# The running state of three head groups in one accumulator bank, updated once a chunk by VectorE and faded on GpSimd

## The chip, the cores and the metric

The kernel runs on one core of a Trainium2 chip. The metric is the device time in microseconds (us) of one execution. The kernel before took 490.86 us (median of three runs, 487.56 to 493.79). TensorE is called PE here, VectorE DVE, ScalarE ACT, GpSimd POOL, and the queue that issues all DMAs SP.

## What is computed

A recurrence over 768 time steps for 4 batches of 8 heads (head size 40) feeds two matrix products with ReLU between them over the time axis ("token mixing") and two over the 320 channels ("channel mixing"). The recurrence:

```
for t in range(S):
    m_new = np.maximum(f_gate[:, :, t] + m, i_gate[:, :, t])
    f_stab = np.exp(f_gate[:, :, t] + m - m_new)
    i_stab = np.exp(i_gate[:, :, t] - m_new)
    m = m_new
    C = f_stab[:, :, None, None] * C + i_stab[:, :, None, None] * np.einsum('bhd,bhe->bhde', vt, kt)
    n = f_stab[:, :, None] * n + i_stab[:, :, None] * kt
    h_tilde = np.einsum('bhde,bhe->bhd', C, qt)
    nq = np.einsum('bhd,bhd->bh', n, qt)[:, :, None]
    y[:, :, t] = sigmoid(o_gate) * h_tilde / np.maximum(np.abs(nq), 1.0)
```

Then, for each batch with x the 768 x 320 output: u = x + (relu(x^T W1) W2)^T and out = u + relu(u Wc1) Wc2.

## The kernel before

**Chunks.** Time is cut into six chunks (c) of 128 steps. Inside a chunk the recurrence is a masked product of queries and keys; what comes from earlier chunks is a product of the queries with a running state, one 40 x 41 matrix per head (the 41st column carries n). The eight heads lie in three groups of 3, 3 and 2 (g), so a step is m = 3c + g, 18 steps a batch, and a group's state is a tile of 120 partitions by 123 columns of which only the diagonal 40 x 41 blocks count. The state `st` has two buffers; chunk c reads buffer c % 2 and builds the other.

**One step of attention.** PE computes the scores of step m (L892), then the chunk's contribution to the state of step m-1 into the bank `pN` (`step_state`, L906), then the values of step m - lag (`step_values`): the product with the state (L930) and the products with the weighted scores (L939 in batch 0, L949 later). The lag is 1 in batch 0 and 2 in the other batches. DVE multiplies the scores by their decay (L710), then runs `state` for step m-1, then the rounding remainder of the scores (`p_low`, L719, not in batch 0), and, once a chunk, the normalisation of the finished output (`values`, L760 to L771) and its remainder (`x_low`, L777).

**The state before.** For each group DVE masks the block sums out of `pN` into `stn` (L740), fades the old state by `dec` (L746) and adds the two (L749); for chunk 0 one masking copy (L736) is the whole of it. All groups write the same columns 0 to 122 of `pN`, so PE waits before each L906 until DVE has read the group before (`n_read`). `step_values` of group g waits for that group's addition alone (`st_added`).

**POOL.** For each chunk POOL weighs the values of the chunk (`vw`, L477, which PE needs for L906), scales the queries by the decay (`scale_q`, L463, which PE needs for L930) and masks the decay of the next chunk (`mask`, L455, which ACT needs for its exponentials, L541). From batch 1 on it also computes rounding remainders between them (`rest`, L444, and L488, L493).

**Stages.** The attention of batch 0 runs by itself, with loads of its inputs and of the weights on the DMA queue. Each later batch's attention is laid into the mixing layers of the batch before it: steps 0 and 1 in token mixing, and one step in each of the 24 slots of channel mixing after that (slot s carries step s + 2). In a slot PE computes a tile of the hidden layer (L1044 to L1049), the attention step, and the projection of the slot before (L972); ACT and DVE split the hidden tile into two parts (L637, L834). The mixing of the last batch has no attention beside it. In the first batch ACT and DVE also split the weights as they arrive (L514, L700).

**The DMA queue.** SP issues the loads in a written order: for chunk c the keys and queries, the decays `gb` (L306, after `y_mm` of chunk c-2), keys and values `kv` (L319, after `n_mm` and `y_mm`), the decays for the queries `gq` (L330) and the queries `qd` (L333, after `q_scaled`), with the weight loads between them (L343 to L347, each after `w_lo` of the piece two before it).

## Time and profile before

| | |
|---|---|
| median of three runs | 490.86 us (487.56 to 493.79) |
| the profiled execution's own span | 483.8 us |
| PE matmul busy | 452.6 us (94% of the span) |
| DVE busy | 283.3 us (59%), 660 instructions |
| ACT busy | 227.9 us (47%) |
| POOL busy | 158.7 us (33%), 212 instructions |
| chain of work that ended last | PE 72%, ACT 8%, DMA 8%, DVE 6%, issue 4% |

Busy shares are averages over stages with different limits, so the stage is what to look at. A wait in the list of waits is the idle time of one engine just before an instruction, put down to whatever released it last. The chain that ended last goes back from the last instruction, at each step to what released it; only work that lies on it can move the end.

### The profile page before, as it was taken

How to read it: one execution, taken by the hardware profiler on the slowest of the kernel's cores; microseconds unless marked ns; L12 is line 12 of the kernel's file. 1: busy time of each engine (PE TensorE's matmuls, PEld its weight loads, DVE VectorE, ACT ScalarE, POOL GpSimd, SP SyncE). 2: the span in 40 equal slices, each digit the busy share in tenths (PEclk: the TensorE clock that was granted, in tenths of full speed). 3: DMA queues.
4: the chain of work that ended last, by engine and by line, in shares of the span. 5: the costliest groups of instructions: out<-in, count | busy, mean ns of one | idle time of the engine just before them, and what ended most of it. 6: DMA issues, size and time to landing. Idle time of an engine off the chain costs nothing.

```text
span 483.8 us, 9416 instructions
## 1 busy us (share of the span) xinstructions
PE 452.6 (94%) x3408; PEld 414.3 (86%) x3408; DVE 283.3 (59%) x660; ACT 227.9 (47%) x564; POOL 158.7 (33%) x212
## 2 busy tenths in 40 slices
PE   5988898879999999899999999899999999999996
PEld 3556587768999999789999999789999998899996
DVE  7486676567888424678778324668887424421312
ACT  2744347945666224866666223865665212311111
POOL 3434223255665202176664202276654000000000
PEclk9797789998999999999999999999999999999999
DMA  8698986364444401345444401344431001000101
GB/s 222 199 256 222 220 229 175 86 186 113 122 126 151 134 0 42 114 126 139 126 119 149 122 0 42 113 133 133 134 103 43 1 1 41 1 0 1 42 0 41
DMA packets 71493, 50.92 MB, mean 105 GB/s; under 512 B 3572, under 2 KB 67252, under 8 KB 71448
## 3 DMA queue, kind: packets, MB, share of 16 engines
q1 hardware_dynamic: 71448, 50.33, 37.5%
q8 instruction: 27, 0.44, 0.4%
q14 instruction: 18, 0.15, 0.1%
HBM read 46.27 MB, written 4.04 MB: 104 GB/s over the span
## 4 chain that ended last, share of the span: by engine, by line
PE 72%; ACT 8%; DMA 8%; DVE 6%; issue 4%; SPq 2%; DVEq 0%; ACTq 0%
PE pC L972 30%; PE pA L1044 6%; PE pA L1045 6%; PE pA L1046 6%; PE pS L892 5%; DMA gq<-g_dram 4%; PE pY L949 4%; PE pA L972 3%; PE pA L1048 3%; PE pA L1049 3%; PE pY L930 2%; DMA stage<-w_ch_dram 2%; PE pN L906 2%; ACT gb L541 2%; DMA g_dram<-pb 1%
## 5 line engine op out<-in xcount | busy, mean ns | idle before, releaser
L834 DVE SCALAR_TENSOR_TENSOR h_lo<-pA,h_hi 128x384 fp32r<-128x384 f32 x96 | 53.2, 554 | 118.5 <-ACT h_hi L637 118.5
L637 ACT ACTIVATE h_hi<-pA 128x384 fp32r<-128x384 f32 x96 | 46.7, 486 | 134.5 <-PE pA L1049 134.5
L972 PE MATMUL pC<-wc_hi,h_hi 128*128 128x320 f32 x288 | 94.1, 327 | 0.1
L972 PE MATMUL pC<-wc_lo,h_hi 128*128 128x320 f32 x288 | 89.2, 310 | 0.0
L972 PE MATMUL pC<-wc_hi,h_lo 128*128 128x320 f32 x288 | 89.0, 309 | 0.0
L444 POOL TENSOR_TENSOR gb<-gb,pb 128x384 f32<-128x384 f32 (+1 forms) x54 | 46.8, 867 | 104.5 <-ACT pb L551 104.4
L541 ACT ACTIVATE gb<-gb,aT 128x128 f32<-128x128 f32 x192 | 62.9, 389 | 12.0 <-POOL gb L455 12.0
L1044 PE MATMUL pA<-uT_hi,wc_hi 128*128 128x384 f32 x192 | 65.6, 342 | 2.5 <-DVE uT_hi L812 2.5
L1045 PE MATMUL pA<-uT_lo,wc_hi 128*128 128x384 f32 x192 | 64.7, 337 | 0.0
L1046 PE MATMUL pA<-uT_hi,wc_lo 128*128 128x384 f32 x192 | 64.4, 336 | 0.0
L972 PEld LDWEIGHTS pC<-wc_hi,h_hi 128*128 128x128 f32 x288 | 54.4, 189 | 0.9 <-issue 0.3
L719 DVE TENSOR_TENSOR pb<-gb,pb 128x384 bf16<-128x384 f32 (+1 forms) x54 | 44.9, 831 | 17.1 <-ACT pb L557 16.0
L972 PEld LDWEIGHTS pC<-wc_lo,h_hi 128*128 128x128 f32 x288 | 54.6, 190 | 0.0
L972 PEld LDWEIGHTS pC<-wc_hi,h_lo 128*128 128x128 f32 x288 | 54.4, 189 | 0.0
L455 POOL TENSOR_SCALAR_AFFINE_SELECT gb<-gb 128x384 f32<-128x384 f32 (+1 forms) x72 | 35.5, 524 | 48.0 <-DMA gb<-g_dram 40.6
L892 PE MATMUL pS<-qz,kd 120*128 120x384 f32 (+1 forms) x120 | 47.7, 479 | 2.3 <-DVE gb L710 2.3
L551 ACT ACTIVATE pb<-gb 128x384 bf16<-128x384 f32 (+1 forms) x54 | 26.3, 487 | 37.2 <-DVE gb L710 36.5
L1044 PEld LDWEIGHTS pA<-uT_hi,wc_hi 128*128 128x128 f32 x192 | 36.1, 188 | 3.4 <-DVE uT_hi L812 3.4
L906 PEld LDWEIGHTS pN<-vw,kv 128*120 128x120 f32 (+1 forms) x120 | 20.8, 179 | 19.4 <-issue 11.1
L1045 PEld LDWEIGHTS pA<-uT_lo,wc_hi 128*128 128x128 f32 x192 | 36.2, 188 | 0.0
L1046 PEld LDWEIGHTS pA<-uT_hi,wc_lo 128*128 128x128 f32 x192 | 36.1, 188 | 0.0
L949 PE MATMUL pY<-vb,pb 128*128 128x41 bf16 x864 | 30.6, 181 | 3.4 <-DVE pb L719 3.4
(113 smaller groups left out, 871.7 us busy)
## 6 DMA issues: line engine op xcount, KB each, us to landing
gb<-g_dram SPq DMA_DIRECT2D x23, 512.0 KB, 4.1
kv<-kvN_dram SPq DMA_DIRECT2D x24, 324.0 KB, 5.5
kd<-kT_dram SPq DMA_DIRECT2D x24, 180.0 KB
qz<-qT_dram SPq DMA_DIRECT2D x72, 60.0 KB
out_dram<-u SPq DMA_DIRECT2D x24, 160.0 KB, 1.9
gq<-g_dram SPq DMA_DIRECT2D x60, 60.0 KB
qd<-qT_dram SPq DMA_DIRECT2D x20, 180.0 KB, 5.2
x<-o_gate_dram SPq DMA_DIRECT2D x4, 640.0 KB, 4.3
```

What stands on the lines that cost most here:

```text
L444: nc.gpsimd.tensor_tensor(tile, tile, pb[:, g, 0, 0:HEADS[g], :], ALU.subtract).then_inc(p_rest, 1)
L455: nc.gpsimd.affine_select(out=tile, in_=tile, compare_op=ALU.is_ge, fill=NEG, base=0, pattern=[[0, HEADS[g]], [1, L]], channel_multiplier= ...
L541: last = nc.scalar.activation(tile, tile, ACT.Exp, bias=aT[:, c, bass.ds(head, 1)])
L637: nc.scalar.activation(h2[0][:, slot % 2], pA[slot % 2][:, 0:HALF], ACT.Relu).then_inc(h2_hi, 1)
L719: nc.vector.tensor_tensor(pb[:, g, 2, 0:n, :], gb[:, c % R, GH * g:GH * g + n, :], pb[:, g, 1, 0:n, :], ALU.subtract).then_inc(p_split, 1)
L834: nc.vector.scalar_tensor_tensor(h2[1][:, slot % 2], pA[slot % 2][:, 0:HALF], 0.0, h2[0][:, slot % 2].bitcast(F32), ALU.max, ALU.subtract) ...
L892: mm(scores_bank(ba, m)[:, 0:n * L], kd[0:n * D, r, g, :], qz[0:n * D, r, g, 0:n, :].rearrange("p h t -> p (h t)"), start=True, stop=True) ...
L949: last = mm(sums[:, head * E1:(head + 1) * E1], pb[:, g, a, j, :], vb[:, c % 2, v, head, :], start=first, stop=i == len(PAIRS) - 1, skip_g ...
L972: ins = mm(dst, a[p], b[q], start=first and n == 0, stop=last and n == 2)
L1044: mm(dst, wc1[0][:, t, f], uh[:, t, cols], start=t == 0, stop=False)
L1045: mm(dst, wc1[0][:, t, f], ul[:, t, cols], start=False, stop=False)
L1046: mm(dst, wc1[1][:, t, f], uh[:, t, cols], start=False, stop=False)
```

## The change

The bank `pN` now holds the sums of all three groups side by side (columns 0 to 368). PE writes the three groups of a chunk without a wait between them, and waits only before group 0, until DVE has read the chunk before. DVE runs `state` once a chunk, after the scores of step 3(c+1), when all three groups are there: one multiplication of 120 x 369 from `pN` into `stn` and one addition of 120 x 369 (for chunk 0 the multiplication alone). The fading of the old state is one POOL multiplication of 120 x 369 a chunk (`decay`, for chunks 1 to 4 of each batch), placed after the mask of the next chunk; it waits for `st_added` of the chunk before and for `y_mm` of the chunk before. `step_values` now waits in every group for the addition of the whole chunk. `dec` gets one more row of zeros, and the unused columns of `pN` are cleared once, because group 2 has only two heads.

```diff
--- before.py
+++ after.py
@@ -100,13 +100,13 @@
         gq = sb("gq", [ROWS, R, NG, L])
         pb = sb("pb", [128, NG, 3, GH, L], BF16)
         st = sb("st", [ROWS, 2, NG, GH, E1])
-        stn = sb("stn", [ROWS, GH, E1])
+        stn = sb("stn", [ROWS, NG, GH, E1])
         blocks = sb("blocks", [ROWS, GH, E1])
         den = sb("den", [128, H])
         aT = sb("aT", [128, NC, NH])
         wT = sb("wT", [128, NC, NH])
-        dec = sb("dec", [128, NH, NC])
+        dec = sb("dec", [128, NH + 1, NC])
         glc = sb("glc", [NH, NC])
         ident = sb("ident", [128, 128])
@@ -193,6 +193,7 @@
         g_masked = sem("g_masked")
         gq_exp = sem("gq_exp")
         q_scaled = sem("q_scaled")
+        sums_cleared = sem("sums_cleared")
         v_weighed = sem("v_weighed")
         s_mm = sem("s_mm")
         p_ready = sem("p_ready")
@@ -256,6 +257,10 @@
             return NG * ((NC - 1) * ba + min(c + 1, NC - 1)) if c >= 0 else states(ba - 1, c + NC)
+        def n_reads(ba, c):
+
+            return (NC - 2) * ba + max(c - 1, 0)
+
         def inters(ba, c):
             if c < 0:
@@ -462,6 +467,18 @@
                 pool.wait_ge(gq_exp, inters(ba, c))
                 nc.gpsimd.tensor_tensor(qd[:, r], qd[:, r], gq[:, r], ALU.mult).then_inc(q_scaled, 1)
+            def decay(ba, c):
+
+
+                old, new = st[:, c % 2], st[:, (c + 1) % 2]
+                fade = dec[0:ROWS, bass.ds(H * ba, NG * GH), c].rearrange("p (g h) -> p g h", h=GH)
+                if ba == 0 and c == 1:
+                    pool.wait_ge(wT_ready, 2)
+                pool.wait_ge(st_added, (NC - 1) * ba + c)
+                pool.wait_ge(y_mm, STEPS * ba + NG * c)
+                nc.gpsimd.tensor_tensor(new, old, fade.unsqueeze(3).broadcast_to([ROWS, NG, GH, E1]),
+                                        ALU.mult).then_inc(st_decayed, 1)
+
             def attention(ba):
                 mask(ba, 0)
                 for c in range(NC):
@@ -480,6 +497,8 @@
                             scale_q(ba, c)
                         if c < NC - 1:
                             mask(ba, c + 1)
+                            if c > 0:
+                                decay(ba, c)
                         continue
                     if c < NC - 1:
                         pool.wait_ge(v_weighed, (NC - 1) * ba + c + 1)
@@ -494,6 +513,8 @@
                     rest(ba, NG * c + 1)
                     if c < NC - 1:
                         mask(ba, c + 1)
+                        if c > 0:
+                            decay(ba, c)
                     rest(ba, NG * c + 2)
             for ba in range(B):
@@ -595,7 +616,7 @@
                 if m == -1:
                     act.wait_ge(wsum_ready, 1)
                     nc.scalar.activation(wT[:, :, :], wT[:, :, :], ACT.Exp).then_inc(wT_ready, 1)
-                    nc.scalar.activation(dec[:, :, :], dec[:, :, :], ACT.Exp).then_inc(wT_ready, 1)
+                    nc.scalar.activation(dec[:, 0:NH, :], dec[:, 0:NH, :], ACT.Exp).then_inc(wT_ready, 1)
                 if m >= 0 and m % 2 == 0 and done < EARLY_PIECES:
                     split_hi(done)
                     done += 1
@@ -658,6 +679,8 @@
             nc.vector.memset(st[:, :, :, :, :], 0.0)
+            nc.vector.memset(dec[:, NH:NH + 1, :], 0.0)
+            nc.vector.memset(pN[:, GH * (NG - 1) * E1:NG * GH * E1], 0.0).then_inc(sums_cleared, 1)
             nc.vector.memset(carry, 1.0)
             nc.vector.memset(ones, 1.0)
             link(nc.vector.memset(glc[:, :], 0.0))
@@ -688,10 +711,10 @@
             dve.wait_ge(aT_mm, 1)
             nc.vector.tensor_copy(aT[:, :, :].rearrange("p c h -> p (c h)"), pN[:, 0:NC * NH]).then_inc(aT_ready, 1)
             dve.wait_ge(gl_mm, 1)
-            nc.vector.tensor_copy(dec[:, :, :], pY[:, 0:NH * NC].rearrange("p (h c) -> p h c", c=NC)).then_inc(gl_read, 1)
+            nc.vector.tensor_copy(dec[:, 0:NH, :], pY[:, 0:NH * NC].rearrange("p (h c) -> p h c", c=NC)).then_inc(gl_read, 1)
             dve.wait_ge(aT_ready, 1)
             dve.wait_ge(gl_read, 1)
-            nc.vector.tensor_tensor(wT[:, :, :], aT[:, :, :], dec[:, :, :].rearrange("p h c -> p c h"),
+            nc.vector.tensor_tensor(wT[:, :, :], aT[:, :, :], dec[:, 0:NH, :].rearrange("p h c -> p c h"),
                                     ALU.add).then_inc(wsum_ready, 1)
             def split_lo(n):
@@ -719,34 +742,26 @@
                 nc.vector.tensor_tensor(pb[:, g, 2, 0:n, :], gb[:, c % R, GH * g:GH * g + n, :], pb[:, g, 1, 0:n, :],
                                         ALU.subtract).then_inc(p_split, 1)
-            def state(ba, m):
-
-                c, g = divmod(m, NG)
-                k = STEPS * ba + m
-                ks = NG * (NC - 1) * ba + m
-                n = HEADS[g]
-                new, old = st[0:n * D, (c + 1) % 2, g, 0:n, :], st[0:n * D, c % 2, g, 0:n, :]
-                sums = pN[0:n * D, 0:n * E1].rearrange("p (h e) -> p h e", e=E1)
-                keep = blocks[0:n * D, 0:n, :]
-                dve.wait_ge(n_mm, ks + 1)
-                if k >= NG:
-                    dve.wait_ge(y_mm, k - NG + 1)
+            def state(ba, c):
+
+
+                sums = pN[0:ROWS, 0:NG * GH * E1].rearrange("p (g h e) -> p g h e", g=NG, h=GH)
+                keep = blocks[:, :, :].unsqueeze(1).broadcast_to([ROWS, NG, GH, E1])
+                new = st[:, (c + 1) % 2]
+                dve.wait_ge(n_mm, NG * ((NC - 1) * ba + c + 1))
                 if c == 0:
-
-                    nc.vector.tensor_tensor(new, sums, keep, ALU.mult).then_inc(n_read, 1)
+                    dve.wait_ge(blocks_ready, 3)
+                    dve.wait_ge(sums_cleared, 1)
+                    if ba > 0:
+                        dve.wait_ge(y_mm, STEPS * ba)
+                    nc.vector.tensor_tensor(new, sums, keep, ALU.mult).then_inc(st_added, 1)
                     return
-                if ba > 0 or m > NG:
-                    dve.wait_ge(st_added, NG * (NC - 2) * ba + m - NG)
-                nc.vector.tensor_tensor(stn[0:n * D, 0:n, :], sums, keep, ALU.mult).then_inc(n_read, 1)
-                d_col = dec[0:n * D, bass.ds(H * ba + GH * g, n), c].unsqueeze(2).broadcast_to([n * D, n, E1])
-                if c == 1:
-                    dve.wait_ge(n_read, ks - NG + 1)
-                else:
-                    dve.wait_ge(st_added, NG * (NC - 2) * ba + m - 2 * NG + 1)
-                nc.vector.tensor_tensor(new, old, d_col, ALU.mult).then_inc(st_decayed, 1)
-                dve.wait_ge(n_read, ks + 1)
-                dve.wait_ge(st_decayed, NG * (NC - 2) * ba + m - NG + 1)
-                nc.vector.tensor_tensor(new, new, stn[0:n * D, 0:n, :], ALU.add).then_inc(st_added, 1)
+                if c > 1 or ba > 0:
+                    dve.wait_ge(st_added, (NC - 1) * ba + c)
+                nc.vector.tensor_tensor(stn[:, :, :, :], sums, keep, ALU.mult).then_inc(n_read, 1)
+                dve.wait_ge(n_read, (NC - 2) * ba + c)
+                dve.wait_ge(st_decayed, (NC - 2) * ba + c)
+                nc.vector.tensor_tensor(new, new, stn[:, :, :, :], ALU.add).then_inc(st_added, 1)
             def values(ba, c):
@@ -780,8 +795,8 @@
                 if m < STEPS:
                     scores(ba, m)
-                if 1 <= m <= STEPS - NG:
-                    state(ba, m - 1)
+                if m % NG == 0 and 0 < m < STEPS:
+                    state(ba, m // NG - 1)
                 if ba > 0 and 1 < m <= STEPS:
                     p_low(ba, m - 1)
                 c = chunk_at(ba, m, 0)
@@ -899,11 +914,15 @@
                 ks = NG * (NC - 1) * ba + m
                 n, r = HEADS[g], c % R
                 pe.wait_ge(v_weighed, (NC - 1) * ba + c + 1)
-                if ks != 0:
-                    pe.wait_ge(n_read, ks)
-                else:
+                if g == 0 and c == 1:
+                    pe.wait_ge(st_added, (NC - 1) * ba + 1)
+                elif g == 0 and n_reads(ba, c) > 0:
+                    pe.wait_ge(n_read, n_reads(ba, c))
+                if ks == 0:
                     pe.wait_ge(aT_ready, 1)
-                mm(pN[0:n * D, 0:n * E1], kv[:, r, GH * g * D:(GH * g + n) * D],
+                if ks == NG - 1:
+                    pe.wait_ge(sums_cleared, 1)
+                mm(pN[0:n * D, GH * g * E1:(GH * g + n) * E1], kv[:, r, GH * g * D:(GH * g + n) * D],
                    vw[:, c % 2, GH * g:GH * g + n, :].rearrange("p h e -> p (h e)"),
                    start=True, stop=True).then_inc(n_mm, 1)
@@ -923,10 +942,7 @@
                 first = g == 0
                 if c > 0:
                     pe.wait_ge(q_scaled, inters(ba, c))
-                    if c == 1:
-                        pe.wait_ge(n_read, NG * (NC - 1) * ba + g + 1)
-                    else:
-                        pe.wait_ge(st_added, NG * (NC - 2) * ba + NG * (c - 2) + g + 1)
+                    pe.wait_ge(st_added, (NC - 1) * ba + c)
                     mm(sums[:, GH * g * E1:(GH * g + n) * E1], qd[0:n * D, r, g, :],
                        st[0:n * D, c % 2, g, 0:n, :].rearrange("p h e -> p (h e)"),
                        start=first, stop=False, skip_group_check=True)
```

## Rows read from the trace of the kernel before

**Rows 1.** By stretch: length; busy PE, PEld, DVE, ACT, POOL; PE clock, DMA share, GB/s.
```profile
17.00:73.00 56.00, 48.83 (x256) 36.28 (x255) 37.68 (x102) 25.39 (x64) 18.19 (x28) 0.85 0.94 231
73.00:120.00 47.00, 39.47 (x314) 34.74 (x313) 32.46 (x74) 32.28 (x78) 19.98 (x24) 0.96 0.49 138
120.00:183.00 63.00, 63.00 (x544) 60.60 (x541) 39.60 (x92) 30.43 (x80) 26.21 (x35) 1.00 0.37 105
183.00:291.00 108.00, 105.45 (x888) 99.62 (x887) 68.60 (x161) 58.20 (x148) 45.46 (x59) 1.00 0.36 105
```

**Rows 2.** The chain that ended last, in order of time: start, us, what.
```profile
53.60 6.71 DMA gq<-g_dram
...
66.73 0.97 DVE wc_lo L700
...
67.72 4.75 DMA stage<-w_ch_dram
```

**Rows 3.** List of waits, PE, 14 to 75 us: total, times, longest.
```profile
PE pN L906 <- DVE stn L740: 3.3, 4, 1.5
PE pN L906 <- DVE st L736: 1.2, 1, 1.2
```

**Rows 4.** Groups by line, last two by shape: count, busy us, mean ns, idle before.
```profile
L749 DVE TENSOR_TENSOR st<-st,stn 120x123 f32<-120x123 f32 (+1 forms) x48 | 14.8, 309 | 5.0
L746 DVE TENSOR_TENSOR st<-st,dec 120x123 f32<-120x123 f32 (+1 forms) x48 | 14.7, 307 | 0.0
...
L740 DVE TENSOR_TENSOR stn<-pN,blocks 120x123 f32<-120x123 f32 x32 | 8.7, 272 | 0.1
...
L740 DVE TENSOR_TENSOR stn<-pN,blocks 80x82 f32<-80x82 f32 x16 | 3.7, 229 | 0.0
```

**Rows 5.** Timeline of DVE and PE at step 15 of batch 0: start, us, instruction.
```profile
62.84 0.54 DVE L710 TENSOR_TENSOR gb<-pS,gb 128x384 f32<-128x384 f32 x1
63.30 0.23 DVE L740 TENSOR_TENSOR stn<-pN,blocks 80x82 f32<-80x82 f32 x1
63.45 0.23 DVE L746 TENSOR_TENSOR st<-st,dec 80x82 f32<-80x82 f32 x1
63.62 0.63 PE L930 MATMUL pY<-st,qd 120*128 120x123 f32 x2
63.78 0.24 DVE L749 TENSOR_TENSOR st<-st,stn 80x82 f32<-80x82 f32 x1
63.95 0.48 DVE L760 TENSOR_TENSOR x<-pA,x 128x320 f32<-128x320 f32 x1
```

**Rows 6.** Timeline of POOL in batch 0, with the idle time before in brackets.
```profile
39.70 0.74 POOL L477 TENSOR_TENSOR vw<-kv,wT 128x328 f32<-128x328 f32 x1
41.62 1.00 POOL L463 TENSOR_TENSOR qd<-qd,gq 120x384 f32<-120x384 f32 x1 [1.19 <-DMA qd<-qT_dram]
61.10 1.00 POOL L463 TENSOR_TENSOR qd<-qd,gq 120x384 f32<-120x384 f32 x1 [2.08 <-DMA qd<-qT_dram]
```

**Rows 7.** Timeline, 28 to 30 us: POOL and DVE working on SBUF together.
```profile
28.05 1.40 POOL L455 TENSOR_SCALAR_AFFINE_SELECT gb<-gb 128x384 f32<-128x384 f32 x3 [3.31 <-DMA gb<-g_dram]
28.61 0.57 DVE L746 TENSOR_TENSOR st<-st,dec 120x123 f32<-120x123 f32 x1
```

**Rows 8.** Timeline of two slots with attention in them: DVE and PE.
```profile
124.13 0.56 DVE L834 SCALAR_TENSOR_TENSOR h_lo<-pA,h_hi 128x384 fp32r<-128x384 f32 x1 [1.34 <-ACT h_hi L637]
125.07 0.23 DVE L740 TENSOR_TENSOR stn<-pN,blocks 80x82 f32<-80x82 f32 x1
126.06 0.94 DVE L719 TENSOR_TENSOR pb<-gb,pb 128x256 bf16<-128x256 f32 x1 [0.25 <-ACT pb L557]
127.87 0.38 PE L906 MATMUL pN<-vw,kv 128*120 128x123 f32 x2
```

**Rows 9.** Timeline of DVE, batch 0's first slots, step 6 beside the weight splitting.
```profile
113.06 0.24 DVE L749 TENSOR_TENSOR st<-st,stn 80x82 f32<-80x82 f32 x1
113.56 0.94 DVE L719 TENSOR_TENSOR pb<-gb,pb 128x256 bf16<-128x256 f32 x1 [0.25 <-ACT pb L557]
```

## What the change will do to the time, predicted

> **What bounds the kernel now.** I read the busy time by stage first, because the change touches every stage but the last. From 120 us to the end of that batch PE is busy 63.00 of 63.00 us at full clock, and in the next batch 105.45 of 108 us, while DVE is busy 63% of those stretches and POOL 42% [rows 1]. There only PE's own instructions, or a wait that PE does not have now, can move the time. In the first stage, 17 to 73 us, PE is idle for 56.00 - 48.83 = 7.2 us, but the DMA engines are busy 94% of it [rows 1], and the chain that ended last runs through loads there: 6.71 us for the decays of chunk 5, later DVE's weight remainder (0.97 us) and behind it a weight load of 4.75 us [rows 2]. From 73 to 120 us PE is idle 7.5 us, DMA share 0.49: there the weights still arrive, and the chain goes over ACT and DVE.
>
> Then the list of waits: the ping-pong between PE and DVE on `pN` costs PE 3.3 + 1.2 = 4.5 us in five waits, all in the first stage [rows 3]. In the later stages the same dependency exists and costs nothing: in a slot DVE has taken the sums out at 125.07 + 0.23 = 125.3 us, and PE writes `pN` next at 127.87 us, 2.6 us later [rows 8].
>
> **DVE's work.** An instruction from `pN` takes 272 ns for 123 columns and 229 ns for 82 [rows 4], so about 1.05 ns a column: 369 columns cost 272 + 246 x 1.05 = 530 ns. The addition has no 369-column row. If it goes by the same slope it is 0.53 us; if its columns stay as dear as on the average now, 14.8 us over 16 chunks of 328 columns [rows 4], it is 14.8 / 16 x 369 / 328 = 1.04 us. I take 0.6 us as the mean and 0.54 us where POOL is quiet, nearer the slope, since one long instruction pays the fixed part once. Before, the 48 masks, fades and additions are 8.7 + 3.7, 14.7 and 14.8 us [rows 4], and the 12 copies of chunk 0 at the masks' mean of 0.26 us are 3.1 us: 45 us. After: 20 x 0.53 + 16 x 0.6 = 20 us. DVE loses about 25 us of work. None of it is in front of PE in the slots: DVE waits 1.34 us for ACT in such a slot and again 0.25 us before `p_low` [rows 8], so the saving lengthens those waits.
>
> **What the clustering costs.** The work that is left comes in one piece after the scores of every third step. In a quiet stretch DVE now goes from the mask (63.30) to the next operation, `values` (63.95), in 0.65 us [rows 5]. With the two long ones it is 0.53 + 0.10 of waiting for the result (the fade ends at 63.45 + 0.23 and the addition starts at 63.78 [rows 5]) + 0.47 for the addition (an instruction's follower starts 0.07 us before its end: 62.84 + 0.54 against 63.30): 1.10 us, so 0.45 us later. What is late then:
>
> - In batch 0 `values` of chunk 4 at step 15, then ACT's and DVE's weight split, and the weight load behind it, which is on the chain [rows 2]. Nothing covers this: +0.45 us. The same 0.45 us at steps 6, 9 and 12 sits in front of loads of the DMA queue that is full anyway (share 0.94), and steps 4, 5, 7, 8 and so on each give 0.75 us of DVE back. I put these at 0, with +0.5 us each at worst (1.5 us in all).
> - PE's values of group 0 need the whole state, not only its first group. At step 16 the product with the state starts at 63.62 [rows 5], and the new addition ends at about 63.30 + 0.63 + 0.54 = 64.47: 0.85 us later. PE then has its own slack, since the scores of step 17 come from DVE after the same weight split (66.73 + 0.97) [rows 2]. Covered; without the cover 0.85 us.
> - At step 6 of batch 1, in the stretch where DVE also splits weights, the last addition starts at 113.06 and `p_low` at 113.56 after a wait of 0.25 us [rows 9]. The 0.45 us eats the 0.25 and leaves +0.2 us on the chain. From there PE never idles again in this batch, so nothing gives it back.
> - In a slot the pair ends at about 125.07 + 1.17 = 126.24, still 1.6 us before PE's 127.87 [rows 8]. Zero. Without this margin it would be some 0.6 us at each of 12 chunk boundaries.
>
> **PE.** It issues the same matmuls. What goes is the wait before groups 1 and 2. Of the 4.5 us [rows 3] those in front of group 0 stay. The others are refunded only if the loads behind them start earlier, and with DMA at 0.94 they do not land earlier. I take 0.2 us for them; bounds 0 and 4.5 us.
>
> **POOL's fade.** 120 x 369, two SBUF inputs. The nearest rows are 0.74 us for 328 columns with a broadcast operand and 1.00 us for 384 columns without [rows 6]; I take 0.9 us, between them by width (bounds 0.83, the first scaled by 369/328, and 1.0), and 16 of them are 14 us on an engine with 33% busy. It waits for `st_added` and `y_mm` of the chunk before, and behind it on POOL stand `vw`, `scale_q` and the next mask, for which PE and ACT wait. In batch 0 each fade falls between the mask and `vw` or `scale_q`, and before `scale_q` POOL sits idle for the load of `qd`: 1.19 us in chunk 3, 2.08 us in chunk 5 [rows 6]. The smallest cover, 1.19 us, holds a fade of 0.9 us; uncovered it would be 0.9 us for each of the four. Its own waits are over by then: it stands behind the mask of the next chunk, which waits for a load that SP sends only after `y_mm`. In the slots it delays one `rest` by 0.9 us, whose result ACT uses a whole step later.
>
> POOL and DVE disturb each other: a fade of 120 x 123 on DVE takes 0.57 us while POOL masks [rows 7], against some 0.27 us for the same columns from `pN` [rows 4]. The Trainium skill (GPSIMD Engine Reference, Key points) says that the two share SBUF interfaces and contend when a DVE instruction has two SBUF inputs, and in its Engine selection section it advises against two-input elementwise work on GpSimd, at about twice the time of DVE. By that factor (an estimate) the fade would take 2 x 0.53 = 1.06 us, still under the smallest cover, and the sum would stand. By the row, the addition doubles while a fade of POOL runs beside it.
>
> **The sum.** Against the profiled execution: 483.8 + 0.45 (end of the first stage) + 0.2 (step 6 of batch 1) - 0.2 (waits of PE) + 0 (slots) = 484.3, so +0.5 us. The median of the runs lies 7.1 us above the profiled span; what separates them is not touched. 490.86 + 0.5 = 491.4 us.
>
> **The rivals.**
>
> - *Refund.* The five waits of PE were what held the DMA queue back, because SP's loads wait for `y_mm` and `n_mm`. For it: SP's loads of `gb` and `kv` follow PE's counts. Against it: a DMA share of 0.94 leaves 3.4 us of 56 in which they could run earlier. Full refund: 490.9 - 4.5 = 486.4 us.
> - *Clustered state on the path.* Each of the four boundaries in batch 0 costs 0.45 to 0.6 us at DVE and the first `values` of a chunk another 0.3: about +3 us, 494 us. For it: the chain does go over DVE at step 15. Against it: the other steps give back more.
> - *PE waits in every slot boundary.* The long pair comes so late that PE waits before group 0 in the slots too. It decides from the point at which DVE ends more than 1.6 us later than I put it. With 12 boundaries of 0.8 us or more, 10 us: 501 us, slower than before by over 2%.
> - *Contention.* With 16 fades of 0.9 us, each stretching the DVE instruction beside it to double, DVE has up to 7 us more work. Where DVE is on the chain (the first stage and the first slots, five fades) that is +2 us: 493.4 us. The page named above would have it so; the row of 0.57 us bears it out, but DVE mostly waits where the fades fall.
>
> **Chances and range.** Forecast (within 2 us of 491.4) 0.60; refund 0.17; clustered state 0.12; contention 0.06; slot boundaries 0.05. The runs of before spread by 3 us to either side. The range goes from the refund, 486.0, to just past the clustered state with that spread, 496.0. About 2% is what a measurement of this kernel can tell from no change: under 481 us no case reaches except a full refund with disturbance (0.03); over 500.7 us only the slot rival (0.05); within, 0.92.
>
> **What the profile after would show.** DVE busy near 258 us and POOL near 173 us; the wait of L906 for `stn` gone except before group 0; 16 POOL multiplications near 0.9 us, each followed in batch 0 by a shorter wait for `qd`; DVE's mask at 0.53 us; the stretch from 120 us on unchanged to 0.3 us. I am wrong if PE shows idle time before L906 or L930 in the slots, if the first mixing starts more than 1.5 us away from where it did, or if POOL's fade takes 2 us.

## The result and the profile after

The changed kernel takes 494.81 us (median of four runs, 493.14 to 496.97) against 489.21 us (485.81 to 493.79) for the kernel before on the same chip: a ratio of 1.014, 95% interval 1.0085 to 1.0194. A second measurement (e0 below) gave 1.0132 (1.0094 to 1.0171). The change costs some 6 us where +0.5 us had been forecast. Ratios and intervals are formed from executions in the chip's faster state alone, and medians in us are over all executions.

Rows of the two kernels stand for the same work under shifted line numbers: L710, L719, L740, L749, L760, L777, L834, L906, L930, L972 and L1044 are now L733, L742, L761, L764, L775, L792, L849, L925, L946, L988 and L1060; the fade L746 has gone to POOL as L479.

Busy times first, from the page of the changed kernel: engine, busy us, share of the span, instructions.

```profile
PE 458.7 (93%) x3408; PEld 420.5 (85%) x3408; DVE 267.5 (54%) x542; ACT 228.3 (46%) x564; POOL 174.9 (35%) x228
```

DVE lost 15.8 us of busy time and POOL gained 16.2, and still the span grew. By stretches of the changed kernel, with the columns of [rows 1] and the last two bounds moved by about 7 us with the work:

```profile
17.00:73.00 56.00, 47.76 (x229) 35.66 (x228) 32.39 (x66) 25.17 (x62) 22.22 (x32) 0.77 0.85 221
73.00:120.00 47.00, 40.11 (x294) 35.36 (x292) 28.28 (x59) 31.18 (x75) 17.26 (x22) 0.95 0.43 124
120.00:190.00 70.00, 68.04 (x586) 65.21 (x587) 41.96 (x83) 32.49 (x86) 33.11 (x42) 1.00 0.38 112
190.00:299.50 109.50, 107.18 (x887) 100.88 (x886) 63.96 (x131) 58.38 (x148) 49.73 (x63) 0.98 0.36 103
```

Against [rows 1] the first stretch shows the DMA share down from 0.94 to 0.85 and the granted clock from 0.85 to 0.77; the last one holds the same work (887 matmuls for 888) in 109.5 us for 108, at a mean granted clock of 0.98 for 1.00.

The clearest measure of place is the start of token mixing in each batch (first matmul of L972, now L988), which cuts the run into five parts. Lengths in us, from the rows of that line:

| kernel | to mixing 1 | 1 to 2 | 2 to 3 | 3 to 4 | 4 to end |
|---|---|---|---|---|---|
| before | 68.5 | 115.0 | 107.4 | 107.7 | 85.2 |
| before, second profiled execution (e10) | 68.7 | 115.6 | 107.6 | 107.5 | 84.9 |
| changed | 72.4 | 118.0 | 109.0 | 108.2 | 85.1 |
| changed, second profiled execution (e0) | 73.0 | 118.8 | 108.8 | 108.3 | 84.9 |

The last part has no attention beside it and does not move. Three things stand out: a loss of about 4 us before the first mixing, one of 2.4 to 3.8 us between the first and the second, and one of 0.5 to 1.6 us in the other two parts that have slots. The profiled executions of the kernel before were among its fastest (span 483.8 and 484.3 us; the time of a run is 1.8 us above its span in all these kernels, and the median of this one is 488 to 491 us), those of the changed kernel near its median, so the sum of these differences, 8.9 us, is more than the 6 us of the medians. The part from the first mixing to the second above all is uncertain: in the other profiled executions with the state by groups in batch 0 it takes 116.7 to 119.4 us, with and without the change in the slots.

The slots alone can be taken out of the parts. From the first `h_lo` of a batch's channel mixing to the last one (23 slots), the two middle parts take 86.4 to 86.7 us in the two executions of the kernel before and 87.3 to 87.9 us in those of the changed one: 0.9 us more a batch. The rest of the changed kernel's 109.0 us in the table is not the slots': PE's granted clock was 0.95 between the start of that mixing and its first slot, and that stretch took 19.6 us, for 18.95 us at full clock. Such a stretch occurs with either kernel (19.5 us at 0.95 in e6).

The cause in the slots is in plain sight. The timeline of DVE in the kernel before, batch 3, around the slot in which group 2's state, `p_low` and `x_low` meet; start, duration, instruction, and idle time before it in brackets:

```profile
326.48 0.56 DVE L834 SCALAR_TENSOR_TENSOR h_lo<-pA,h_hi 128x384 fp32r<-128x384 f32 x1 [1.56 <-ACT h_hi L637]
...
327.90 0.24 DVE L749 TENSOR_TENSOR st<-st,stn 80x82 f32<-80x82 f32 x1
328.39 0.94 DVE L719 TENSOR_TENSOR pb<-gb,pb 128x256 bf16<-128x256 f32 x1 [0.25 <-ACT pb L557]
329.26 1.28 DVE L777 TENSOR_TENSOR x_lo<-x,x_hi 128x320 fp32r<-128x320 f32 x1
330.47 0.55 DVE L834 SCALAR_TENSOR_TENSOR h_lo<-pA,h_hi 128x384 fp32r<-128x384 f32 x1
...
334.98 0.55 DVE L834 SCALAR_TENSOR_TENSOR h_lo<-pA,h_hi 128x384 fp32r<-128x384 f32 x1
...
339.15 0.56 DVE L834 SCALAR_TENSOR_TENSOR h_lo<-pA,h_hi 128x384 fp32r<-128x384 f32 x1 [1.56 <-ACT h_hi L637]
```

and the same stretch in the changed kernel:

```profile
334.53 0.56 DVE L849 SCALAR_TENSOR_TENSOR h_lo<-pA,h_hi 128x384 fp32r<-128x384 f32 x1 [1.67 <-ACT h_hi L658]
335.01 0.55 DVE L733 TENSOR_TENSOR gb<-pS,gb 128x384 f32<-128x384 f32 x1
335.47 0.53 DVE L761 TENSOR_TENSOR stn<-pN,blocks 120x369 f32<-120x369 f32 x1
336.04 0.55 DVE L764 TENSOR_TENSOR st<-st,stn 120x369 f32<-120x369 f32 x1
336.50 1.14 DVE L742 TENSOR_TENSOR pb<-gb,pb 128x256 bf16<-128x256 f32 x1
337.57 1.28 DVE L792 TENSOR_TENSOR x_lo<-x,x_hi 128x320 fp32r<-128x320 f32 x1
338.77 0.55 DVE L849 SCALAR_TENSOR_TENSOR h_lo<-pA,h_hi 128x384 fp32r<-128x384 f32 x1
...
340.79 0.97 DVE L742 TENSOR_TENSOR pb<-gb,pb 128x384 bf16<-128x384 f32 x1 [1.01 <-ACT pb L578]
...
343.23 0.55 DVE L849 SCALAR_TENSOR_TENSOR h_lo<-pA,h_hi 128x384 fp32r<-128x384 f32 x1
...
347.40 0.56 DVE L849 SCALAR_TENSOR_TENSOR h_lo<-pA,h_hi 128x384 fp32r<-128x384 f32 x1 [1.67 <-ACT h_hi L658]
```

From one `h_lo` to the next the three slots of a chunk take 3.99, 4.51 and 4.17 us before and 4.24, 4.46 and 4.17 us after: 12.67 and 12.87 us (the next chunks 12.56 and 12.83). The slot with the state in one piece is 0.25 us longer, with no idle time left in it after its first `h_lo`, and the other two give back 0.05 us, although DVE has some 0.8 us less to do in each. What it no longer does there turned into waiting for ACT: 1.01 us in front of `p_low`, where the kernel before waits 0.23 us at the same place (its timeline at 130.15 us). Only four chunks of a batch have the mask, the addition and `x_low` in one slot. Over them the two middle parts lose 0.29 us a chunk on the mean of both profiled executions of each kernel (12.86 for 12.56 us), 1.2 us a batch, and the first chunk, whose state is the mask alone, gives 0.2 to 0.4 us back (12.05 for 12.28 to 12.47 us). That is the 0.9 us above.

The chain that ended last says whose time it is. In the kernel before it runs over PE's matmuls alone there; in the changed one (chain in order of time: start, us, what) it is DVE and ACT:

```profile
335.01 0.55 DVE gb L733
335.55 0.46 DVE stn L761
...
336.04 0.55 DVE st L764
336.58 1.06 DVE pb L742
337.64 0.75 DVE x_lo L792
...
338.77 0.55 DVE h_lo L849
339.31 0.48 DVE gb L733
...
339.81 0.53 ACT pb L572
340.34 0.42 ACT pb L578
```

On the page the chain is now 67% PE, 10% DVE and 9% ACT, where it was 72%, 6% and 8%.

Another piece of the chain, in batch 1, shows how this reaches PE: from 160.01 us it runs over `h_lo`, the scores on DVE, ACT's work on `pb` (L572, L578) and `p_low` to `values`, and PE waits for `values` to leave `pY`. Timeline of PE in the changed kernel:

```profile
163.75 0.46 PE L946 MATMUL pY<-st,qd 120*128 120x123 f32 x2 [0.46 <-DVE x L775]
```

How often that happens stands in the list of waits from 120 to 400 us (total, times, longest). First the kernel before, then two lines of the changed kernel, then e5, in which one instruction of DVE was moved out of the full slot and in which this line is the only one of its kind:

```profile
PEld pY L930 <- DVE x L760: 1.2, 3, 0.5
```

```profile
PEld pY L946 <- DVE x L775: 3.7, 5, 1.1
PE pY L946 <- DVE x L775: 2.1, 4, 0.9
```

```profile
PEld pY L946 <- DVE x L775: 0.9, 3, 0.3
```

(PEld is PE's loading of weights. The second profiled execution of the kernel before has 1.7 us in four such waits and 0.9 us in one of PE itself, that of the changed kernel 5.1 us in seven and 2.8 us in four.)

### The profile page after: what moved, and what is told of

It reads as the page before. It is cut to its first block, busy times and chain, and to the rows that moved or that the text cites. A ratio compares the mean times of both kernels' runs of the same rounds, so it can differ in the third digit from the quotient of the medians.

```text
span 492.7 us, 9224 instructions
## 1 busy us (share of the span) xinstructions
PE 458.7 (93%) x3408; PEld 420.5 (85%) x3408; DVE 267.5 (54%) x542; ACT 228.3 (46%) x564; POOL 174.9 (35%) x228
## 4 chain that ended last, share of the span: by engine, by line
PE 67%; DVE 10%; ACT 9%; issue 6%; DMA 6%; SPq 1%; POOL 1%; DVEq 0%; POOLq 0%; ACTq 0%
PE pC L988 25%; PE pA L1060 5%; PE pA L1061 5%; PE pA L1062 5%; PE pA L988 5%; PE pS L907 4%; PE pY L965 3%; PE pA L1064 3%; PE pA L1065 3%; PE pY L946 2%; ACT gb L562 2%; DVE gb L733 2%; DMA gb<-g_dram 2%; DVE pb L742 2%; PE pN L925 2%
## 5 line engine op out<-in xcount | busy, mean ns | idle before, releaser
L849 DVE SCALAR_TENSOR_TENSOR h_lo<-pA,h_hi 128x384 fp32r<-128x384 f32 x96 | 53.2, 554 | 122.0 <-ACT h_hi L658 122.0
L988 PE MATMUL pC<-wc_hi,h_hi 128*128 128x320 f32 x288 | 94.0, 326 | 0.1
L988 PE MATMUL pC<-wc_lo,h_hi 128*128 128x320 f32 x288 | 89.2, 310 | 0.0
L988 PE MATMUL pC<-wc_hi,h_lo 128*128 128x320 f32 x288 | 89.0, 309 | 0.0
L449 POOL TENSOR_TENSOR gb<-gb,pb 128x384 f32<-128x384 f32 (+1 forms) x54 | 49.2, 912 | 101.7 <-ACT pb L572 101.7
L1060 PE MATMUL pA<-uT_hi,wc_hi 128*128 128x384 f32 x192 | 65.8, 342 | 2.5 <-DVE uT_hi L827 2.5
L742 DVE TENSOR_TENSOR pb<-gb,pb 128x384 bf16<-128x384 f32 (+1 forms) x54 | 46.6, 864 | 32.7 <-ACT pb L578 32.6
L988 PEld LDWEIGHTS pC<-wc_hi,h_hi 128*128 128x128 f32 x288 | 54.3, 189 | 0.9 <-issue 0.4
L988 PEld LDWEIGHTS pC<-wc_lo,h_hi 128*128 128x128 f32 x288 | 54.6, 190 | 0.0
L988 PEld LDWEIGHTS pC<-wc_hi,h_lo 128*128 128x128 f32 x288 | 54.5, 189 | 0.0
L460 POOL TENSOR_SCALAR_AFFINE_SELECT gb<-gb 128x384 f32<-128x384 f32 (+1 forms) x72 | 36.7, 542 | 47.5 <-DMA gb<-g_dram 39.6
L572 ACT ACTIVATE pb<-gb 128x384 bf16<-128x384 f32 (+1 forms) x54 | 26.3, 487 | 44.4 <-DVE gb L733 43.5
L1060 PEld LDWEIGHTS pA<-uT_hi,wc_hi 128*128 128x128 f32 x192 | 36.3, 189 | 3.4 <-DVE uT_hi L827 3.4
L925 PEld LDWEIGHTS pN<-vw,kv 128*120 128x120 f32 (+1 forms) x120 | 21.8, 183 | 15.6 <-issue 6.4
L507 POOL TENSOR_TENSOR kv<-kv,vb 128x328 f32<-128x328 f32 x18 | 15.1, 838 | 55.7 <-ACT vb L548 55.3
```

Source lines behind the costliest of these rows:

```text
L449: nc.gpsimd.tensor_tensor(tile, tile, pb[:, g, 0, 0:HEADS[g], :], ALU.subtract).then_inc(p_rest, 1)
L460: nc.gpsimd.affine_select(out=tile, in_=tile, compare_op=ALU.is_ge, fill=NEG, base=0, pattern=[[0, HEADS[g]], [1, L]], channel_multiplier= ...
L742: nc.vector.tensor_tensor(pb[:, g, 2, 0:n, :], gb[:, c % R, GH * g:GH * g + n, :], pb[:, g, 1, 0:n, :], ALU.subtract).then_inc(p_split, 1)
L849: nc.vector.scalar_tensor_tensor(h2[1][:, slot % 2], pA[slot % 2][:, 0:HALF], 0.0, h2[0][:, slot % 2].bitcast(F32), ALU.max, ALU.subtract) ...
L925: mm(pN[0:n * D, GH * g * E1:(GH * g + n) * E1], kv[:, r, GH * g * D:(GH * g + n) * D], vw[:, c % 2, GH * g:GH * g + n, :].rearrange("p h ...
L988: ins = mm(dst, a[p], b[q], start=first and n == 0, stop=last and n == 2)
```

## The experiments

All ratios are to the kernel before, with 95% intervals; "mixing 1" is the start of the first token mixing.

**e0: the changed kernel once more, for the spread.**

> The changed kernel itself, beside the parts of it on one chip, as the yardstick for them. Every theory expects its ratio to the kernel before again near 1.014, about +7 us. A ratio under 1.005 would say that the loss was one of the executions and not of the change.

Measured: 495.79 us, ratio 1.0132 (1.0094 to 1.0171). The loss is there again.

**e1 and e2: half of the change each.** In e1 batch 0 keeps the state by groups and batches 1 to 3 are changed; in e2 it is the other way round (the list reads "c", "g", "g", "g"). The fade, the waits of PE and the columns of `pN` follow the style of the batch.

```diff
+STYLE = ['g', 'c', 'c', 'c']
...
-                if m % NG == 0 and 0 < m < STEPS:
+                if STYLE[ba] == "g" and 1 <= m <= STEPS - NG:
+                    group_state(ba, m - 1)
+                if STYLE[ba] != "g" and m % NG == 0 and 0 < m < STEPS:
                     state(ba, m // NG - 1)
```

> The change in batches 1 to 3 alone; batch 0's state is built group by group in the narrow bank and faded on VectorE as before. First theory (the loss arises in the first stage, where the values of a chunk follow its state after one step, so PE waits for the whole chunk's addition, and its clock falls): about +1.5 us, 1.003, what the slots of the later batches cost. Second theory (the clustered work of VectorE every third step delays the slots of channel mixing): +4 us or more, 1.008 or more, most of the loss.

> The change in batch 0 alone; batches 1 to 3 as before. First theory (first stage): +5 us, 1.010, nearly the whole loss. Second theory (slots): +1 to +2 us, 1.003. If both parts together give clearly less than the change, the loss needs both.

Measured: e1 1.0070 (1.0038 to 1.0102), e2 1.0073 (1.0049 to 1.0097). The two halves cost about the same, 3.4 and 3.6 us, each uncertain by 1.5 us or less, and add up to the whole. In e1 the parts between mixings 2 and 4 are 108.8 and 108.2 us, much as in the changed kernel; in e2 they are 107.9 and 107.7. So there are two losses, one in batch 0 and one in the slots, and each needs its own explanation. Neither of the two theories had that: the first put nearly all of the loss in batch 0, the second most of it in the slots.

**e3: the fade on DVE, in one piece.**

```diff
+                fade = dec[0:ROWS, bass.ds(H * ba, NG * GH), c].rearrange("p (g h) -> p g h", h=GH)
+                dve.wait_ge(y_mm, STEPS * ba + NG * c)
+                nc.vector.tensor_tensor(new, st[:, c % 2], fade.unsqueeze(3).broadcast_to([ROWS, NG, GH, E1]),
+                                        ALU.mult).then_inc(st_decayed, 1)
```

> The changed kernel, but the fade of 120x369 is done by VectorE between the mask and the addition, and POOL does none. Theory that POOL's fade is to blame (it delays what stands behind it on POOL and stretches VectorE's work on SBUF): the loss goes, 1.00. Theory that the clustering on VectorE is to blame: VectorE's cluster grows by another 0.5 us a chunk, so the loss stays and grows, 1.016 to 1.020.

Measured: 508.54 us, 1.0390 (1.0351 to 1.0430). Taking the fade off POOL costs 13 us more, so POOL's fade is not the main cost; what it costs by itself e3 can't tell, since DVE got the work in its place. The parts from mixing 2 to 4 are 113.0 and 112.1 us, and the slot with the state grows. DVE in e3:

```profile
343.99 0.56 DVE L893 SCALAR_TENSOR_TENSOR h_lo<-pA,h_hi 128x384 fp32r<-128x384 f32 x1 [1.67 <-ACT h_hi L669]
...
346.02 1.07 DVE L801 TENSOR_TENSOR st<-st,stn 120x369 f32<-120x369 f32 x1
...
349.18 0.55 DVE L893 SCALAR_TENSOR_TENSOR h_lo<-pA,h_hi 128x384 fp32r<-128x384 f32 x1
```

That slot is 5.19 us long for 4.24. The fade itself takes 0.54 us of DVE, and the addition behind it now takes 1.07 us for 0.55: it lies beside POOL's `rest`, which starts at 345.65 and takes 1.05 us. Four chunks of 0.95 us are the 3.8 to 4.0 us that each of the two parts grows by, so this length goes to the end undiminished: DVE's work in this slot is on the path.

**e4: the addition in three.**

```diff
-                nc.vector.tensor_tensor(new, new, stn[:, :, :, :], ALU.add).then_inc(st_added, 1)
+                for g in range(NG):
+                    n = HEADS[g]
+                    part = new[0:n * D, g, 0:n, :]
+                    nc.vector.tensor_tensor(part, part, stn[0:n * D, g, 0:n, :], ALU.add).then_inc(st_added, 1)
```

> The changed kernel with its addition cut into three, one per head group, so that TensorE's product with the state of group 0 waits for 123 columns and not for 369. Mask and fade stay whole. Theory 'TensorE waits for the whole state': group 0 gets its state about 0.27 us earlier and the waits in front of L946 shrink; the ratio to the kernel before falls from 1.014 to under 1.010. Theory 'DVE's piece is too long': three additions of about 0.28 us with 0.07 us of overlap take some 0.1 to 0.2 us more than the one of 0.54 us, so every piece gets longer; the ratio stays at 1.013 to 1.020.

Measured: 497.94 us, 1.0176 (1.0135 to 1.0217), mixing 1 at 73.0 us. An earlier state for group 0 buys nothing; that e4 is slower than the changed kernel is within the two intervals. The forecast length of the pieces, 0.1 to 0.2 us more, was wrong. DVE in the full slot of e4:

```profile
340.63 2.17 DVE L806 TENSOR_TENSOR st<-st,stn 120x123 f32<-120x123 f32 x3
342.72 0.41 DVE L753 TENSOR_TENSOR pb<-gb,pb 128x256 bf16<-128x256 f32 x1
343.06 0.48 DVE L834 TENSOR_TENSOR x_lo<-x,x_hi 128x320 fp32r<-128x320 f32 x1
```

The first addition takes 0.29 us; the second and the third take 1.01 and 1.03 us beside POOL's `rest` and `scale_q` of 0.92 and 1.04 us (340.78 to 342.69 us). Then `p_low` and `x_low` take 0.41 and 0.48 us, where the changed kernel has 1.14 and 1.28 us and POOL's third instruction takes 1.55 us for 1.06 us. The slot is 4.34 us long, for 4.24. So some 1.5 of the 4.24 us of the changed kernel's full slot, and 1.3 us in the kernel before, are DVE's time beside POOL and not its own work, and splitting the addition moved that time to other instructions and took none of it away. e4 can't tell the length of the piece from the contention.

**e5 and e6: `x_low` out of the full slot, in the changed kernel and in the kernel before.**

```diff
-                c = chunk_at(ba, m, 2)
+                c = chunk_at(ba, m, 4 if ba else 2)
```

> The changed kernel with one operation of DVE moved: x_low of batches 1 to 3 (the subtraction that writes x_lo, 1.28 us) goes from the step that also holds the state (every third one, m mod 3 = 0) two steps later, to the step that holds neither the state nor values (m mod 3 = 2). Theory 'overfull slot': in the step with the state DVE does h_lo 0.47 + scores 0.46 + mask 0.53 + addition 0.54 + p_low 1.14 + x_low 1.28 = 4.4 us, more than TensorE's slot of about 4.2 us; without x_low it is 3.1 us. Then the two middle stages come back from 108.9 and 108.2 us to 107.4 to 107.8 us, the stage before them from 117.9 to about 116 us, and the ratio falls from 1.014 to about 1.007. Theory 'only the first stage and the load order matter': nothing changes, 1.012 to 1.016.

> The control: the same move of x_low in the kernel before. Its slots are set by TensorE (107.4 and 107.7 us for the two middle stages), and DVE's waits there are for ScalarE. Theory 'overfull slot': the step with x_low holds 4.0 us of DVE's work in the kernel before, it fits, so the move changes nothing: ratio 0.998 to 1.001. If the kernel before were held back by its slots as well, it would gain: under 0.997.

Measured: e5 490.96 us, 1.0017 (0.9979 to 1.0055), parts 2 to 3 and 3 to 4 of 107.1 us each, less than the 107.4 and 107.7 of the kernel before. e6 486.43 us, 0.9948 (0.9916 to 0.9979). One moved instruction takes 1.15% off the changed kernel. It takes 0.5% off the kernel before too, which I had not expected: I had put e6 at 0.998 to 1.001. DVE in e5, from the slot with the state on:

```profile
332.76 0.56 DVE L849 SCALAR_TENSOR_TENSOR h_lo<-pA,h_hi 128x384 fp32r<-128x384 f32 x1 [1.67 <-ACT h_hi L658]
...
334.73 1.15 DVE L742 TENSOR_TENSOR pb<-gb,pb 128x256 bf16<-128x256 f32 x1
336.59 0.56 DVE L849 SCALAR_TENSOR_TENSOR h_lo<-pA,h_hi 128x384 fp32r<-128x384 f32 x1 [0.72 <-ACT h_hi L658]
...
343.62 1.02 DVE L792 TENSOR_TENSOR x_lo<-x,x_hi 128x320 fp32r<-128x320 f32 x1
345.36 0.56 DVE L849 SCALAR_TENSOR_TENSOR h_lo<-pA,h_hi 128x384 fp32r<-128x384 f32 x1 [0.72 <-ACT h_hi L658]
```

DVE waits for ACT again before every `h_lo` but one: the three slots take 3.83, 4.61 and 4.16 us, 12.60 in all. `p_low` is as long as before the move (1.15 us): the contention with POOL is still there, but the slot has room for it. In the list of waits from 120 to 400 us `h_lo` waits for `h_hi` 36 times in the changed kernel (61.7 us) and 47 times in e5 (64.2 us). The kernel before has 39 such waits and e6 has 47, so a part of its slots was at the edge as well: the 23 slots of the two middle parts of e6 take 86.3 us each, for 86.4 to 86.7 us before. That its mean parts (107.3 and 107.9 us) do not show it comes from the stretch at the lower granted clock named above. At 0.2 us a batch the slots explain some 0.7 of the 2.5 us of e6's 0.5%; where the rest comes from stays open.

**e7: one step more between scores and values in batch 0.**

```diff
-FIRST_LAG = 1
+FIRST_LAG = 2
```

> The changed kernel with one step more between scores and values in batch 0 (FIRST_LAG 2 for 1), so that TensorE's product with the state of group 0 comes one step (about 1.5 us) after the step in which DVE makes the state. Theory 'whole-chunk wait in batch 0': the idle times of 1.5 to 5 us in front of L946 in the first stage shrink, the clock stays granted, and the first mixing starts at about 70 us in place of 72.5, although the last values come one step later (+1.5 us at most in that sum): ratio 1.008 to 1.011. Theory 'the order of work on DVE and the load queue': the first mixing stays at 72 to 74 us, ratio 1.013 to 1.018.

Measured: 1.0170 (1.0116 to 1.0224); the median over all its executions, 501.02 us (495.59 to 507.48), is not to be compared with the others. Not a gain, so giving the state more time in batch 0 is no cure; but the kernel before was not run with this lag, and the extra step has a price of its own, so e7 alone refutes nothing. e12 asks the same question better.

**e8 and e9: `values` one step later in batch 0, in the changed kernel and in the kernel before.**

```diff
-                c = chunk_at(ba, m, 0)
+                c = chunk_at(ba, m, 0 if ba else 1)
```

(and the two calls behind it, for ACT's and DVE's split of x, by one step as well)

> The changed kernel with values of batch 0 (and ScalarE's and VectorE's split of x behind it) one step later, so that the step with the whole-chunk state (m mod 3 = 0) no longer holds values as well. In the changed kernel that step holds scores 0.5 + state 1.1 + values about 1.9 = 3.5 us of VectorE's work, and the scores of the next step, for which TensorE's y_mm and behind it SP's loads wait, stand behind it. Theory 'overfull step in batch 0': the first mixing starts at about 70 us in place of 72.4 and the ratio falls from 1.014 to 1.006 to 1.010. Theory 'TensorE waits for the whole state' (the step's content does not matter, only that L946 waits for the last group): first mixing at 72 to 74 us, ratio 1.012 to 1.018.

> The control: the same move in the kernel before, where the step holds scores 0.5 + one group's state 0.75 + values 1.9 = 3.1 us. Theory 'overfull step in batch 0': it gains less than the changed kernel does, 0 to 1 us (0.997 to 1.001), since its last values come one step later as well. If the move gives the same in both kernels, the step's content is not what the change made worse.

Measured: e8 495.04 us, 1.0121 (1.0076 to 1.0166); e9 0.9998 (0.9968 to 1.0028). Mixing 1 of e8 is at 70.8 us, as the theory wanted, but the second is at 190.8 us for 190.4: what was gained by the first mixing was lost by the second. The gap between the two kernels with this edit is 1.2%, as without it (1.3 to 1.4%) within the intervals. The overfull step is not what makes the batch-0 loss.

**e10: the kernel before once more.**

> The kernel before, unchanged, for a second profiled execution of it: its first one is 483.8 us, 5 to 7 us under the median of its runs, whereas the profiled executions of the changed kernels lie 1 to 3 us under theirs. Expected: ratio 1.000; first mixing at 68.5 to 70.5 us; the two middle stages 107.4 and 107.7 us again; and the stage between the first and the second mixing, 115.0 us in the first profile and 117 to 119 us in most others, near 117 us if the first profile was a lucky one there.

Measured: 0.9999 (0.9964 to 1.0034); the parts stand in the table above. Part 1 to 2 is 115.6 us again, not near 117. Both profiled executions of this kernel are faster than its median by 4 to 5 us, so its rows are those of a good execution.

**e11: batch 0 by groups, the other batches changed, `x_low` moved.** The edits of e1 and e5 together.

> The two halves put together: batch 0 with the state by head groups as before, batches 1 to 3 with the changed state and x_low moved away from it. Theory 'the loss is 3 us in batch 0 from its state in one piece and 4 us in the slots from x_low beside it': ratio 0.994 to 0.998, with the first mixing at 70 to 71 us and middle stages of 107.1 us, so under the kernel before and a little under it with x_low alone moved (0.995). Theory 'moving x_low hides only part, the state in one piece still costs in the slots': ratio 0.999 to 1.003.

Measured: 487.05 us, 0.9944 (0.9913 to 0.9976), parts of 107.1 and 107.9 us. With `x_low` elsewhere, the changed state in batches 1 to 3 costs nothing (0.9944 here, 0.9948 in e6 with the old state) and gains nothing that can be measured. From e1 to e11 the move is worth 1.3%. The same follows from e5 and e6: with `x_low` moved the gap between the two kernels is 0.7% for 1.3%, and what is left is the loss of batch 0. So the slots' loss is that of the long piece and `x_low` in one slot. This is the lowest ratio of all, but not apart from e6.

**e12 and e13: PE's products with the scores first in batch 0, the one with the state last.**

```diff
-                if c > 0:
-                    pe.wait_ge(q_scaled, inters(ba, c))
-                    pe.wait_ge(st_added, (NC - 1) * ba + c)
-                    mm(sums[:, GH * g * E1:(GH * g + n) * E1], qd[0:n * D, r, g, :],
...
+                    if c > 0:
+                        pe.wait_ge(q_scaled, inters(ba, c))
+                        pe.wait_ge(st_added, (NC - 1) * ba + c)
+                        mm(sums[:, GH * g * E1:(GH * g + n) * E1], qd[0:n * D, r, g, :],
```

> The changed kernel with TensorE's order turned round in batch 0 alone: a step's products of scores and values (L955, 0.5 to 0.8 us) come first and the product with the state (L946) last, so the wait for the state in one piece stands behind work that needs no state. Theory 'TensorE waits for the whole state in batch 0': the idle time in front of L946 shrinks, the first mixing starts at 70 to 71 us in place of 72.4 and the ratio falls from 1.014 to 1.008 to 1.010. Theory 'the piece itself on DVE or POOL delays others': first mixing stays at 72 to 73 us, ratio 1.012 to 1.015.

> The control: the same turn in the kernel before, where each head group's state was ready three steps earlier and L930 waits for no state. Both theories: 0.998 to 1.002, first mixing 68.5 to 70 us. If the kernel before gains as much as the changed one, the turn helps for a reason that has nothing to do with the change.

Measured: e12 496.27 us, 1.0195 (1.0142 to 1.0247); e13 1.0057 (1.0027 to 1.0086). The turn costs half a per cent in either kernel and helps the changed one no more than the other: the gap stays at 1.4%. One sign went the first theory's way: the first mixing of e12's profiled execution starts at 69.8 us, for 72.4 and 73.0 us (70.7 us in e13). But the second starts at 189.2 us, for 190.4 and 191.8 us (187.4 us in e13), and that execution was the fastest of e12. In its list of waits up to 75 us PE waits for no state in front of the product with it, but 4.2 us in front of L925 for `stn`, as e0 does (5.6 us). So PE's wait for the whole state in front of L946 is not the batch-0 loss, as far as these intervals tell (0.6% on the gap).

**e14: only the mask in batch 0.** Fade and addition are left out there, so the state is the last chunk's sums alone.

```diff
+                if STYLE[ba] == "n":
+                    dve.wait_ge(y_mm, STEPS * ba + NG * c)
+                    nc.vector.tensor_tensor(new, sums, keep, ALU.mult).then_inc(st_added, 1)
+                    return
```

> The changed kernel with fade and addition left out in batch 0 (its state is only the last chunk's masked sums, so this kernel leaves that part of the computation out); the mask of 369 columns still waits for all three groups, and TensorE's group 0 still waits for it. Batches 1 to 3 are those of the changed kernel. VectorE's piece in batch 0 falls from 1.1 to 0.53 us and POOL loses four fades of 0.9 us. Theory 'the length of the piece': the batch-0 part of the loss is gone, ratio 1.006 to 1.009 as with the old state in batch 0 (1.007), first mixing 70 to 70.5 us. Theory 'it is the waiting for all three groups, not the length': it stays at 1.012 to 1.014 and 72 to 73 us.

Measured: 493.98 us, 1.0099 (1.0061 to 1.0137), mixing 1 at 70.4 us, as the first theory has it. The ratio lies between the two theories and its interval reaches both: about half of the batch-0 loss may be the 0.5 us of addition and POOL's four fades, and half the rest. Its second mixing starts at 190.7 us, no earlier than that of the changed kernel.

**e15: `x_low` moved and products first, in the changed kernel.**

> The changed kernel with both edits: x_low of batches 1 to 3 moved away from the state (alone 1.0017) and TensorE's products first in batch 0. If the turned order takes away the batch-0 loss, 0.995 to 0.998; if it does nothing, 1.001 to 1.003.

Measured: 490.23 us, 1.0060 (1.0025 to 1.0096): e5 plus the 0.5% that the turn costs everywhere, worse than either forecast.

**e17 and e18: more filling matmuls in batch 0, in the changed kernel and in the kernel before.**

```diff
-WARM_START, WARM_FIRST, WARM = 8, 6, 2
+WARM_START, WARM_FIRST, WARM = 8, 6, 4
```

> The changed kernel with four in place of two filling matmuls (L875, 0.22 us each at full clock) in every step of batch 0. Theory 'the clock makes the batch-0 loss': the granted clock of 17 to 70 us rises from 0.74 to 0.79 to over 0.85, the changed kernel gains more than the kernel before does with the same edit, and the gap between the two falls from 1.4% to about 0.7 to 1.0%. Theory 'the clock goes with the waits and does not make them': the fillings cost their own 0.44 us a step where TensorE is on the path, both kernels lose alike (up to 1.01 each), and the gap stays at 1.2 to 1.5%.

> The control: the same edit in the kernel before. Theory 'clock': little to gain, since its clock is 0.77 to 0.87 there, 0.998 to 1.003. Theory 'waits': up to 1.01, as much as the changed kernel loses by it.

Measured: e17 492.39 us, 1.0066 (1.0038 to 1.0094); e18 486.45 us, 0.9948 (0.9912 to 0.9984). From 17 to 70 us the granted clock is now 0.87 and 0.96, for 0.79 and 0.84 with two fillings (0.74 and 0.87 in e0 and e10). The kernel before gains 0.5% and the changed one 0.7%, and the gap between them is 1.2% where it was 1.3 to 1.4%. The edit helps both, with the clock as the likely reason, but it is not what tells the two kernels apart, or only for the smallest part. That both would gain I had not forecast.

**What 17 of the runs show of batch 0.** Left out are e3, e7 and e14, whose work or order there is a third one. Over the stretch from 17 to 70 us the eight profiled executions with the state by groups in batch 0 (before, e1, e6, e9, e10, e11, e13, e18) have a DMA share of 0.83 to 0.95, mean 0.90, and mixing 1 at 66.9 to 71.0 us, mean 69.5; nine with it in one piece (changed, e0, e2, e4, e5, e8, e12, e15, e17) have 0.77 to 0.92, mean 0.83, and 69.8 to 74.6 us, mean 72.2. The two groups overlap. Seven hundredths of 53 us are 3.5 us, the size of the loss: the same loads are spread over more time. SP's queue also waits longer for PE's counts, which is my reading of why; whether the queue holds PE back or PE the queue, these runs do not separate. In the list of waits from 17 to 73 us, SP of the changed kernel:

```profile
SPq L311 <- PE pY L955: 6.2, 2, 3.9
SPq L311 <- PE pA L955: 6.1, 2, 4.7
SPq L296 <- PE pC L907: 6.0, 4, 3.4
```

12.3 us at `gb` and 6.0 us at the keys, 18.3 us in all, and 19.9 us in e0, where the kernel before has 10.2 and 2.8 us, 13.0 in all, and 15.7 us in its second profiled execution. In both kernels PE, the queue and the granted clock hang together here. Near the end of the stage e0 still computes scores at a granted clock of about a half, the level of 1.2 GHz (timeline of PE):

```profile
62.66 1.63 PE L907 MATMUL pS<-qz,kd 120*128 120x384 f32 x2
...
66.43 1.63 PE L907 MATMUL pC<-qz,kd 120*128 120x384 f32 x2
```

while e6, as far on in its loads, is back at full granted clock, 2.4 GHz, with its second one:

```profile
61.21 1.63 PE L892 MATMUL pS<-qz,kd 120*128 120x384 f32 x2
...
64.69 0.89 PE L892 MATMUL pC<-qz,kd 120*128 120x384 f32 x2
```

and the next load of keys waits for these scores. Which of the four changed things starts the delay (the mask of 369 columns for all groups, the addition, POOL's fade, PE's single wait) is not settled: e8, e12 and e17 leave the loss as it was within their intervals, e14 may take half of it.

## Why the prediction was wrong, step by step

**What bounds the kernel.** Right as far as it goes: PE is at its limit in the slots of the kernel before. "Only PE's own instructions, or a wait that PE does not have now" even held: the time came as new waits of PE, for `values` (L946, 0.46 us and more). Wrong was where I looked for such a wait: on `pN` and on the state alone, and not behind DVE's queue. DVE is busy 63% of [rows 1], but the share hides that one slot in three was already full but for 0.25 us.

**DVE's work.** The mask was put at 0.53 us and is 0.533; the addition at 0.54 to 0.6 and is 0.545. Groups of the changed kernel, busy us and mean ns:

```profile
L479 POOL TENSOR_TENSOR st<-st,dec 120x369 f32<-120x369 f32 x16 | 14.0, 875 | 0.0
L764 DVE TENSOR_TENSOR st<-st,stn 120x369 f32<-120x369 f32 x16 | 8.7, 545 | 0.6
L761 DVE TENSOR_TENSOR stn<-pN,blocks 120x369 f32<-120x369 f32 x16 | 8.5, 533 | 1.1 <-PE pN L925 1.1
```

With 2.1 us for the copies of chunk 0 that is 19.3 us for 45 before, as forecast. DVE's busy time fell by 15.8 us and not by 25 (267.5 us, forecast 258): the durations of instructions in a row overlap by about 0.07 us, which the busy time of an engine counts once and a sum of durations twice (6.4 us of the difference), and other work of DVE became longer by 3.4 us, 2.5 of them in the 256-column `p_low`. "None of it is in front of PE in the slots, so the saving lengthens those waits": this is right, word for word, and it is why nothing came back.

**The slots, "Zero".** This is the step that failed, with half of the loss. I compared the end of the pair (126.24 us) with PE's next write of `pN` (127.87 us), found 1.6 us of margin, and stopped. Nothing was wrong with the margin: PE does not wait in front of L925 in the slots. But the pair stands in an in-order queue in front of `p_low`, `x_low` and the next `h_lo`, and behind those the next scores, ACT's split, `p_low` and `values`, for which PE does wait. [rows 8] showed the slack of that queue, 0.25 us in front of `p_low` and none behind it. The sum for the slots had to be 0.45 us at DVE less 0.25 us of idle time, 0.2 us a chunk, which is what I did work out for step 6 of batch 1 and then said would not come again. Measured 0.25 us in the full slot; that 0.2 comes so near is in part luck, since the next paragraph finds most of the 0.25 us elsewhere.

**Of the 0.25 us, 0.2 are contention.** The piece in front of `p_low` is 0.97 us before (with the idle 0.25) and 1.03 after, so it eats the gap and 0.06 more. The rest is `p_low` itself, 0.94 and 1.14 us. POOL in the changed kernel and in the kernel before, same slot:

```profile
336.19 1.17 POOL L449 TENSOR_TENSOR gb<-gb,pb 128x384 f32<-128x384 f32 x1 [1.20 <-ACT pb L572]
```

```profile
328.13 0.92 POOL L444 TENSOR_TENSOR gb<-gb,pb 128x384 f32<-128x384 f32 x1 [1.47 <-ACT pb L551]
```

Both start 1.65 us after `h_lo`. Before, the addition ends at 328.14, just as POOL starts, and POOL takes 0.92 us. After, the addition runs to 336.59 over POOL's start, and POOL takes 1.17. `p_low` then ends 0.28 us after POOL in both (329.33 and 329.05; 337.64 and 337.36). These numbers repeat within 0.02 us in all eleven such slots from 120 us on of each profile, and go with the form of the state: e1 has the longer ones from batch 1 on, e2 the shorter ones. So an instruction of DVE with two inputs in SBUF waits here for POOL's: the addition, lying over POOL's start for 0.40 us, makes POOL end 0.25 us later, and POOL hands that on to `p_low`. The Trainium skill (SBUF — State Buffer, Who interferes with whom) says that DVE and GpSimd share a pair of ports as an exclusive lock when the DVE instruction has two SBUF inputs; these starts and ends agree with it in order, and the 0.28 us by which `p_low` outlasts POOL in both kernels would be what it does once the ports are free. This is read from the rows; no run took POOL's work out of the slot. e3 and e4 bear it out from another side: there the additions lie beside POOL and take 1.0 to 1.1 us.

**The end of the first stage, +0.45 us.** Far too small: batch 0 costs 3.6 us by e2. That steps 6, 9 and 12 "sit in front of loads of a queue that is full anyway" failed: these steps were put at 0 because the queue was full (0.94), but its loads wait for PE's counts, and the share fell to 0.85. The worst case that I gave for these, 1.5 us in all, was too low as well. Which of the changed parts delays PE there stays open. The 0.85 us for the whole state before L946 was called covered; e12 speaks for that.

**The wait of PE, -0.2 us, and the rival *Refund*.** No refund came. In the changed kernel's first profile the waits in front of L925 up to 75 us fell from 4.5 to 1.7 us, but one in front of L946 stands in their place, 5.14 us long at 65.32 us, in the stage where L930 had waited for no state. In e0 it stands in front of L925 again, 5.6 us. Only some 1.1 us of it are mask and addition: DVE itself had been idle for 5.22 us until 62.13 us, and the scores before the mask (63.60 us) came right behind ACT's exponentials, which ended at 63.55 us.

**POOL's fade.** Forecast 0.9 us, measured 0.875, POOL busy 174.9 us for 173. The length was right. That it delays nothing is not shown: e3 only shows that DVE is the worse place for it, and in batch 0 it is one of the changed parts that no run took out alone.

**Step 6 of batch 1, +0.2 us.** Right in kind and size (that slot takes 4.89 us before and 5.14 after), and wrong in "once": it comes at every chunk with an addition.

**The sum against the median.** I took 7.1 us between the profiled span and the median for a fixed part. It is 1.8 us; the rest is that the profiled execution was one of the shortest. This did not change the difference that I forecast, but a row of one execution is no more certain than the spread of the executions.

**The rivals.** *Clustered state on the path* had the time, 494 us, at a chance of 0.12, and half of that is luck: it put all of its 3 us in batch 0, where the loss has that size but its cause is open, and nothing in the slots, where the mechanism it describes, a long piece in DVE's queue, is shown. *PE waits in every slot boundary* asked for a wait before group 0 on `pN`, which never came, though a delay at every boundary did. *Contention* put its 2 us on the first stage, beside POOL's fades; what the slots show is contention with POOL's `rest`, and it is most of their 0.25 us. The addition, which was to double beside a fade, took 0.543 to 0.547 us all 16 times. The signs named for being wrong were the right ones: idle time before L946 in the slots (0.46 us) and a first mixing more than 1.5 us away (3.9 us).

## What to carry to other kernels

Before one long piece of work replaces several short ones on an in-order engine, add up everything that this engine does in the step that will hold it, in the order of its queue, and compare that with the length of the step; slack in front of the next reader is no proof, and time saved in other steps comes back only as waiting if those steps end on another engine. If the step overflows, move something that nobody waits for: one instruction (`x_low`) moved by two steps was worth more (1.2 to 1.3%) than the change cost in the slots (0.7%). Look also at what the long instruction lies over on POOL: in the full slot here DVE spent 1.5 of 4.24 us beside POOL, so its lengths there are not those that it has alone.

## What the hardware showed that was not expected

- A two-input DVE instruction of 320 columns takes 0.48 us alone (e6, 60.67 us) and 1.28 us beside POOL's multiplications; moved to another step its mean fell from 0.928 to 0.676 us (changed kernel and e5). The mask from PSUM never stretched (0.526 to 0.545 us over 16, in e3 too). The long addition did not in the changed kernel (0.543 to 0.547), where it starts before POOL's `rest` and POOL is the one that stretches; in e3, where POOL starts first, it takes up to 1.08 us.
- 28 executions of the kernel before, in one measurement on one chip, spread from 483.5 to 492.3 us, 1.8%. The first stage can take different courses: the decays for the first chunk of batch 1 were issued at 57 to 63 us in some executions and at 65 to 67 us in others, in one of the eight with the state of batch 0 by groups and in five of the nine with it in one piece. That alone does not make the loss: in those nine the first mixing starts at 71.8 us on the mean with the late course and at 72.7 us with the early one.
